# A fused attention and two-layer-MLP kernel: each step of a tile in a unit of its own

## What was changed

A tile's squares and root move from unit u+1 to u+2 and its turning to u+3 for every tile. The rounding of an output weight moves into the next unit, behind its activation. The turning stands ahead of the value products on TensorE; the rows of the last four chunks' gates are handled one to two units later, with GpSimd's share of them moved from ahead of the units into units 2 and 3; the first tiles' mask copy moves from GpSimd to ScalarE; six matmuls on constant data are added ahead of unit 0.

```diff
@@ -42,7 +42,7 @@
              + [(0, 0, f, 0, TB) for f in range(SPLIT, NF)]
              + [(b // 3, b, f, TB * (b % 3), TB) for b in range(1, 6) for f in range(NF)])
 UNITS = len(UNIT_LIST)
-COLS_UNIT = 5
+COLS_UNIT = 6
 ENDS = [max(u for u in range(UNITS) if UNIT_LIST[u][1] == b) + 1 for b in range(6)]
 B0, B1 = 3, 6
 PART1 = ENDS[B0 - 1]
@@ -51,9 +51,10 @@
 
 SCORE_AT = {1: 2, 3: 3, 8: 4, 11: 5, 13: 6, 15: 7, 18: 8, 21: 9, 24: 10, 27: 11}
 OWN_AT = {u + 1: t for u, t in SCORE_AT.items()}
-TURN_AT = {u + (3 if u < 14 else 2): t for u, t in SCORE_AT.items()}
+ROOT_AT = {u + 2: t for u, t in SCORE_AT.items()}
+TURN_AT = {u + 3: t for u, t in SCORE_AT.items()}
 EXP_AT = {u - 1: t for u, t in SCORE_AT.items()}
-BEFORE_COLS = B + sum(u < COLS_UNIT for u in TURN_AT)
+BEFORE_COLS = B + sum(u <= COLS_UNIT for u in TURN_AT)
 
 PREP_AT = dict(zip([0, 1, 2, 3, 4, 7, 9, 10, 12, 14], range(2, NF)))
 
@@ -70,7 +71,7 @@
 EARLY = 7
 KEPT = HALF + D
 
-WARM_START, WARM_ROWS, WARM_TURN = 12, 4, 6
+WARM_START, WARM_ROWS, WARM_TURN, WARM_X = 12, 4, 6, 6
 
 
 def updated(t):
@@ -211,8 +212,8 @@
         m_done, kl_own, kl_done, log_done, a_own, a_done, log_hi_done, log_lo_done, a_hi_done, a_lo_done, w_done = (
             sem(n) for n in ("m_done", "kl_own", "kl_done", "log_done", "a_own", "a_done", "log_hi_done",
                              "log_lo_done", "a_hi_done", "a_lo_done", "w_done"))
-        lhs_const, rhs_const, rhs_first, setup_pool, im_done, exps_done, cols_turned, cols_done, diag_done, rhs_own = (
-            sem(n) for n in ("lhs_const", "rhs_const", "rhs_first", "setup_pool", "im_done", "exps_done",
+        lhs_const, rhs_first, setup_pool, im_done, exps_done, cols_turned, cols_done, diag_done, rhs_own = (
+            sem(n) for n in ("lhs_const", "rhs_first", "setup_pool", "im_done", "exps_done",
                              "cols_turned", "cols_done", "diag_done", "rhs_own"))
         bank_done = [sem(f"bank_done{m}") for m in range(2)]
 
@@ -423,9 +424,6 @@
             pool.wait_ge(im_done, 1)
             pool.wait_ge(masks_in, 16)
             nc.gpsimd.tensor_copy(lhs[ROWS:P], mask_l).then_inc(lhs_const, 1)
-            nc.gpsimd.tensor_copy(rhs[1][ROWS:P], mask_r.unsqueeze(1).broadcast_to([P - ROWS, H, L])).then_inc(rhs_const, 1)
-            pool.wait_ge(lhs_const, 1)
-            pool.wait_ge(rhs_const, 1)
             less_m(1)
             keep_logs(1)
             root(0)
@@ -436,21 +434,22 @@
             ban_logs(2)
             weigh_v(1)
             rest_wo(1)
-            less_m(2)
-            keep_logs(2)
             for u in range(LAST_BLOCK):
-                if u in OWN_AT:
-                    root(OWN_AT[u])
+                if u in ROOT_AT:
+                    root(ROOT_AT[u])
                 if u in SCORE_AT:
                     t = SCORE_AT[u]
                     if t < NT - B:
                         decay_state(t)
                         weigh_v(t)
-                    if t + 1 < NT:
-                        ban_logs(t + 1)
                 for n in weight_steps(u)[1]:
                     rest_wo(n)
+                if u in SCORE_AT and SCORE_AT[u] + 1 < NT:
+                    ban_logs(SCORE_AT[u] + 1)
                 if u == 2:
+                    less_m(2)
+                    keep_logs(2)
+                if u == 3:
                     less_log(2)
 
 
@@ -463,9 +462,9 @@
             act.dma_start(ident, const[:, C_IDENT:C_BAN]).then_inc(ident_in, 16)
             act.dma_start(gain_col[:], gains).then_inc(gains_in, 16)
 
-            def first_masks():
+            def first_masks(t):
                 act.wait_ge(masks_in, 16)
-                nc.scalar.activation(rhs[0][ROWS:P], mask_r.unsqueeze(1).broadcast_to([P - ROWS, H, L]),
+                nc.scalar.activation(rhs[t][ROWS:P], mask_r.unsqueeze(1).broadcast_to([P - ROWS, H, L]),
                                      ACT.Copy).then_inc(rhs_first, 1)
 
             def early_exponential(t, g):
@@ -594,7 +593,8 @@
 
             round_logs()
             round_a()
-            first_masks()
+            first_masks(0)
+            first_masks(1)
             early_exponential(0, 0)
             early_exponential(0, 1)
             gate_exponentials(0)
@@ -606,35 +606,36 @@
             sum_squares(0)
             turn_root(0)
             sum_squares(1)
+            turn_root(1)
             round_x(0)
-            turn_root(1)
             round_wo(0)
             round_x(1)
             gate_exponentials(1)
             round_gv(1)
             round_wo(1)
             for u in range(UNITS):
+                gv, out = weight_steps(u)
                 activate(u)
+                if u in ROOT_AT:
+                    sum_squares(ROOT_AT[u])
                 if u in SCORE_AT:
                     exponential(SCORE_AT[u], 1)
+                if u in TURN_AT:
+                    round_x(TURN_AT[u])
+                if u == 5:
+                    gate_exponentials(2)
+                if u > 0:
+                    for n in weight_steps(u - 1)[1]:
+                        round_wo(n)
                 round_hidden(u)
-                if u in OWN_AT:
-                    sum_squares(OWN_AT[u])
-                gv, out = weight_steps(u)
                 for n in gv:
                     round_gv(n)
-                for n in out:
-                    round_wo(n)
-                if u in OWN_AT:
-                    turn_root(OWN_AT[u])
+                if u in ROOT_AT:
+                    turn_root(ROOT_AT[u])
                 if u in EXP_AT:
                     exponential(EXP_AT[u], 0)
                 if u in SCORE_AT:
                     gate_tanh(SCORE_AT[u])
-                if u == 3:
-                    gate_exponentials(2)
-                if u in TURN_AT:
-                    round_x(TURN_AT[u])
                 if u in ENDS:
                     e = ENDS.index(u)
                     if e < B0:
@@ -909,15 +910,18 @@
             rest_gv(0)
             rest_x(0)
             weight_rows(1)
-            stabiliser(2)
             rest_x(1)
             decays(1)
             rest_gv(1)
+            stabiliser(2)
             for u in range(UNITS):
                 if u < TANH_UNITS:
                     gate_hidden(u)
                 if u == 0:
+                    update_state(0)
                     take_columns(1)
+                if u == COLS_UNIT + 1:
+                    take_columns(2)
                 if u in OWN_AT:
                     combine(OWN_AT[u])
                     if OWN_AT[u] < NT - B:
@@ -925,29 +929,28 @@
                 value_hidden(u)
                 if u in SCORE_AT:
                     weigh_scores(SCORE_AT[u])
+                if u == 0:
+                    update_state(1)
                 rest_hidden(u)
+                if u in TURN_AT:
+                    rest_x(TURN_AT[u])
                 if u in OWN_AT:
                     normalise(OWN_AT[u])
                 gv, out = weight_steps(u)
                 for n in gv:
                     rest_gv(n)
-                if u == 0:
-                    update_state(0)
-                    update_state(1)
-                if u == 1:
+                if u == 3:
                     sum_logs(2)
-                if u == 3:
+                if u == 4:
                     weight_rows(2)
+                if u == 5:
                     decays(2)
-                if u == COLS_UNIT:
-                    take_columns(2)
-                if u in TURN_AT:
-                    rest_x(TURN_AT[u])
-                for n in out:
-                    if n == NF:
-                        dve.wait_ge(wo_ready, NF)
-                    if n >= NF:
-                        rest_wo(n)
+                if u > 0:
+                    for n in weight_steps(u - 1)[1]:
+                        if n == NF:
+                            dve.wait_ge(wo_ready, NF)
+                        if n >= NF:
+                            rest_wo(n)
                 if u in ENDS:
                     e = ENDS.index(u)
                     if e < B0:
@@ -1000,10 +1003,7 @@
             def first_exponents(t):
                 pe.wait_ge(lhs_const, 1)
                 pe.wait_ge(a_lo_done, 1)
-                if t == 0:
-                    pe.wait_ge(rhs_first, 1)
-                else:
-                    pe.wait_ge(rhs_const, 1)
+                pe.wait_ge(rhs_first, t + 1)
                 for g in range(2):
                     pe.wait_ge(rhs_own, 2 * t + g + 1)
                     exponents(t, g)
@@ -1168,6 +1168,7 @@
             turn_x(0)
             keep_clock_up(WARM_TURN, y_bank[:, 1])
             turn_x(1)
+            keep_clock_up(WARM_X, y_bank[:, 1])
             for u in range(UNITS):
                 gate_products(u)
                 if u == 0:
@@ -1182,15 +1183,15 @@
                     own_outputs(t, 0)
                     own_outputs(t, 1)
                     state_outputs(t).then_inc(att_out, 1)
+                if u in TURN_AT:
```

(7 more changed lines are left out.)

## What the kernel has to compute

```python
# mLSTM-like attention over S=768 steps, batch 2, 8 heads, head size 40:
m_new = max(f + m, i); C = exp(f+m-m_new)*C + exp(i-m_new)*outer(v, k); n likewise with k
y = sigmoid(o) * (C q) / max(|n q|, 1)
# 1536 tokens x 320 features, d_ff = 1536:
xn = y / sqrt(mean(y*y) + 1e-6) * rms_g
x  = (silu(xn @ w_gate) * (xn @ w_val)) @ w_out
out = (sigmoid(x @ w_gate2) * (x @ w_val2)) @ w_out2
```

## Where the time went without the edit

| what | value |
|---|---|
| time, median of 3 (lowest to highest) | 503.09 us (502.03 to 503.67) |
| profiled execution: its time / its span | 501.87 us / 499.7 us |
| TensorE busy | 471.7 us, 94% |
| VectorE busy | 232.4 us, 47% |
| ScalarE busy | 190.5 us, 38% |
| GpSimd busy | 73.0 us, 15% |
| mean granted clock of TensorE | 0.971 |
| spread of the logs of a tile, issue to landing, median | 4.1 us |

### One profiled run, no edit

One profiled execution on the slowest core, in us unless ns is written; L12 is line 12 of the kernel. 1 busy time (PEld: TensorE's weight loads), 2 busy tenths in 40 slices (PEclk: granted clock), 3 DMA queues, 4 the chain that ended last, 5 costly groups with the idle time before them and its releaser, 6 DMA issues.

```text
span 499.7 us, 7997 instructions
## 1 busy us (share of the span) xinstructions
PE 471.7 (94%) x3101; PEld 389.4 (78%) x3103; DVE 232.4 (47%) x452; ACT 190.5 (38%) x433; POOL 73.0 (15%) x116
## 2 busy tenths in 40 slices
PE   8887589889998999999999999999999999999996
PEld 4577589778777778788888888888888888888884
DVE  7866637566655555544655555222232222322222
ACT  5555414654353533524644555222222222221222
POOL 3693404543223020000000000000000000000000
PEclk9959979799999999999999999999999999999999
DMA  7573713523211130000133220000010000100001
GB/s 214 193 230 109 226 66 116 172 80 99 88 64 55 43 118 1 0 1 1 58 99 126 89 77 0 1 0 2 0 52 1 1 1 0 53 0 1 0 0 52
DMA packets 16516, 31.16 MB, mean 62 GB/s; under 512 B 2256, under 2 KB 10144, under 8 KB 16480
## 3 DMA queue, kind: packets, MB, share of 16 engines
q1 hardware_dynamic: 15968, 30.49, 19.5%
q10 hardware_dynamic: 512, 0.18, 0.2%
HBM read 28.65 MB, written 2.01 MB: 61 GB/s over the span
## 4 chain that ended last, share of the span: by engine, by line
PE 76%; issue 9%; DVE 6%; ACT 4%; POOL 3%; DMA 2%; DVEq 0%; ACTq 0%; POOLq 0%
PE gv_bank L1090 47%; PE y_bank L1141 6%; PE y_bank L1143 6%; PE y_bank L1142 6%; PE tail_bank L1149 3%; PE tail_bank L1150 3%; POOL logs L386 2%; PE att_bank L1035 2%; PE att_bank L1024 1%; ACT prob L483 1%; PE att_bank L1048 1%; DMA logs<-log_store 1%; DMA log_store<-log_row 1%; PE tail_bank L1075 1%; PE att_bank L1061 1%
## 5 line engine op out<-in xcount | busy, mean ns | idle before, releaser
L1090 PE MATMUL gv_bank<-x_hi,gv_split 128*128 128x512 f32 (+1 forms) x790 | 246.7, 381 | 11.6 <-DVE hid L845 7.7
L1090 PEld LDWEIGHTS gv_bank<-x_hi,gv_split 128*128 128x128 f32 x790 | 148.1, 193 | 41.6 <-issue 11.9
L1090 PE MATMUL gv_bank<-x_lo,gv_split 128*128 128x512 f32 (+1 forms) x474 | 176.8, 375 | 0.0
L552 ACT ACTIVATE hid_hi<-hid 128x512 fp32r<-128x512 f32 (+1 forms) x79 | 47.0, 595 | 158.3 <-DVE hid L858 90.5
L1090 PEld LDWEIGHTS gv_bank<-x_lo,gv_split 128*128 128x128 f32 x474 | 91.7, 193 | 14.7
L858 DVE TENSOR_TENSOR hid<-hid,gv_bank 128x512 f32<-128x512 f32 x48 | 33.0, 687 | 131.5 <-PE gv_bank L1090 131.5
L545 ACT ACTIVATE hid<-gv_bank 128x512 f32<-128x512 f32 (+1 forms) x79 | 44.0, 557 | 103.7 <-PE gv_bank L1090 103.7
L865 DVE TENSOR_TENSOR hid_lo<-hid,hid_hi 128x512 fp32r<-128x512 f32 (+1 forms) x79 | 54.3, 687 | 46.4 <-ACT hid_hi L552 46.4
L1141 PE MATMUL y_bank<-hid_hi,wo_split 128*128 128x512 f32 (+1 forms) x158 | 59.7, 378 | 1.6 <-DVE x_lo L878 1.3
L1142 PE MATMUL y_bank<-hid_lo,wo_split 128*128 128x512 f32 (+1 forms) x158 | 59.3, 375 | 0.0
L1143 PE MATMUL y_bank<-hid_hi,wo_split 128*128 128x512 f32 (+1 forms) x158 | 59.3, 375 | 0.0
(11 more groups left out here) (146 smaller groups left out, 383.9 us busy)
## 6 DMA issues: line engine op xcount, KB each, us to landing
gv_raw<-wgv SPq DMA_DIRECT2D x24, 384.0 KB, 3.1
logs<-log_store SPq DMA_DIRECT2D x10, 512.0 KB, 4.1
qk_sb<-qk SPq DMA_DIRECT2D x24, 160.0 KB
wo_raw<-wo SPq DMA_DIRECT2D x24, 160.0 KB, 3.0
v_sb<-v SPq DMA_DIRECT2D x12, 168.0 KB, 3.2
gate<-og SPq DMA_DIRECT2D x12, 160.0 KB, 2.2
k_sb<-k SPq DMA_DIRECT2D x10, 160.0 KB, 4.3
outT<-y_out SPq DMA_DIRECT2D x6, 256.0 KB, 2.0
```

What stands on the lines that cost most here:

```text
L552: nc.scalar.activation(hid_hi[j][:, 0:size], hid[j][:, 0:size], ACT.Copy).then_inc(hi_done, 1)
L1090: mm = pe.matmul(ps[:, 0:size], lhs, rhs, start=(i == 0), stop=(i == len(passes) - 1))
```

## Forecast, written ahead of the run

TensorE was taken to bound the kernel, busy 471.7 of 499.7 us. Gains of 5 + 5 + 2 + 5.3 less 8 + 2 lost gave net 7 to 8 us, and some 3 us more: about 492.5 us, range 483 to 501 us.

## On the chip

Slower: a run takes 1.1% more time than it did.

The changed kernel takes 507.65 us (median of four, 506.59 to 513.52) against 503.21 us before (median of four; the 503.09 us of the table ahead is of three of these): a ratio of 1.0112, 95% interval 1.0058 to 1.0167. It is slower by about 4.4 us by the medians, 5.6 us by the ratio.

What follows compares the result with a forecast made beforehand.

Steps and rivals of the forecast that it cites:

- The output weight: GpSimd's late gate rows stand behind a weight ScalarE rounds a unit later; units 3 and 4 wait, priced within the stalls.
- two stalls: Units 3 and 4, waiting for the last chunks' gate rows on GpSimd: about 4 us each, 8 us lost.
- The gains: Terms of 5 + 5 + 2 + 5.3 us, and some 3 us more from steps such as first states taken earlier.
- the turned tiles: Tiles 7 and 11, turned just ahead of the unit that needs them: about 1 us of wait each, 2 us lost.
- The gain of 5 us by held clock from 23 to 37 us: Six added matmuls fill TensorE's gap at 20 to 22 us; if the clock then holds, 5 us gained.
- The later squares: Squares and root a unit later: 5 of 7.7 us of waits for gated hidden values gained, plus 2 us of half clock.
- The wait for the turned gates: TensorE's wait of 5.3 us ahead of the turned gates goes from its place: 5.3 us gained.
- The way to the other side: New stalls in units 3 and 4 drop the clock for 15 us, early clock not kept: 507 us; slower had chance 0.12.

## Review

### Why the prediction was wrong

The main cause of the slowdown is the order of GpSimd's work. The change lets ScalarE round an output weight one unit later, but GpSimd still takes that weight's remainder at the old place, ahead of the root and the weighted values of the tile. It works in order, so it waits for the rounding, 67.9 us in all instead of 22.2 us, and TensorE and ScalarE wait for what stands behind: TensorE 10.0 us in three waits, the longest 7.5 us, for the weighted values (the values by their weights, which it sums into the state). With nothing changed but GpSimd's remainder moved one unit later as well, the kernel took 492.88 us where the changed one took 507.65 us (0.9785 and 1.0112 of the kernel before); with the rounding put back in its own unit instead, 497.77 us (0.9878). The second cost is the late gate rows, some 5 us. The forecast was 492.5 us, with a range of 483 to 501 us.

Point by point:

- *The output weight was seen, and priced at one place only.* The prediction named it as what the gate rows stand behind in units 3 and 4. The step that failed was to stop there: the same wait stands ahead of the roots and the weighted values of tiles 2 to 7, up to unit 15. The sum held 8 us for two stalls, for rows and weight together, and nothing for the rest. Measured by the ratios, the late weight costs 12 us (10 us by the medians, 507.65 less 497.77) and the late rows 5 us. Between two versions with early rows that differ in the weight's rounding alone (505.39 and 491.65 us) the profiles part by 7.9 us from unit 3 to 7 and by 5.4 us from unit 7 to 16, where the forecast had nothing.
- *The gains were put too high as well.* The sum had 20.3 us of them, less 2 us for the turned tiles. With both losses taken out, rows early and the weight in its own unit, the kernel took 491.65 us, ratio 0.9785, 11 us less than before. So even 492.5 us, the forecast with 8 us of stalls in it, is about what the change gives without them.
- *The stalls by the late gate rows were right in mechanism and too small in size, as they stand in the changed kernel.* Two of about 4 us were forecast; the first is a wait of 7.5 us for the weighted values, the second waits of 3.4 us for the gated hidden values and 2.2 us for the root. TensorE did 2.5 us of work in the ten from 45 to 55 us, and 4.3 us in the ten from 65 to 75 us, where the clock of the second five was 0.52. Taken alone, the late rows cost 5 to 6 us: in the kernel before they made 510.04 us (ratio 1.0124), and put early again in the version with the rounding in its own unit they brought 497.77 to 491.65 us. The forecast of 8 us would have covered the rows; it did not cover the late weight ahead of them.
- *The gain of 5 us by held clock from 23 to 37 us did not come.* The six added matmuls fill the gap ahead of unit 0, but the next gap follows at once: TensorE worked 0.26 us of the two from 24 to 26 us, waiting 2.6 us for the weighted values of tile 1, and the granted clock was 0.50 from 26 to 36 us. Added alone to the kernel before, these matmuls gave 502.20 us, a ratio of 0.9992 (0.9955 to 1.0029). The step was wrong to take the first idle stretch for the only one. The second gap does not always cost the clock: with GpSimd's remainder moved along, TensorE waited 1.96 us there and the clock stayed at 1.00 until 55 us, while with the rows early and the late weight it waited 1.23 us and the clock fell to 0.50. What decides it is open; the length of this wait does not.
- *The later squares were right in kind and put too high in time.* Alone they gave 499.89 us, ratio 0.9943 (0.9909 to 0.9977), and cut the wait for the gated hidden values from 7.7 to 2.4 us, as forecast; but that is 3 to 4 us of time where the sum had 5 and 2. The waits for tiles turned just ahead of their unit were foreseen at 1 us each. In the changed kernel they measured 1.5 and 1.1 us, as foreseen; in the kernel with the later squares alone 1.9 us each, and with tiles 7 to 11 left as they were that kernel took 496.46 us (0.9863).
- *The wait for the turned gates went, but not by its move.* It fell from 5.3 to 1.1 us. It fell as well, to 0.8 us, when the gates stayed in unit 5 and only the squares were later. And the version with early rows and the weight in its own unit took 492.31 us with the gates turned in unit 5 and 491.65 us with them in unit 6. So no run shows a gain by this move, for which the sum held 5.3 us.
- *The way to the other side* that was named, with 507 us, was stalls in units 3 and 4 that drop the clock for 15 us, and an early clock that isn't kept. Both happened: the mean granted clock from 50 to 90 us was 0.71 where it had been 0.91. That the number comes within 1 us of the 507.65 us is in part luck, since it too has nothing for the late weight behind unit 4. Slower was given a chance of 0.12.

Put together by the ratios: the later squares bring 3 us, the steps that were not taken apart 8 us more; the late rows take 5 us and the late weight 12 us, and between 5 and 6 us of loss remain. The chain runs over measured versions, so that it closes is no test of it.

### What to carry to other kernels

When a step moves on one engine, follow every engine that consumes it: an engine that works in order waits at the old place, and all that stands behind is late, however little it has to do with the step (GpSimd was 14% busy here and set the pace). Price such a wait at each unit where the pattern repeats, not only where it was first seen; the trace of the feeding engine shows what stands behind each wait. And look for the next gap before counting the gain of matmuls that fill one: here the clock held over the filled gap, was lost at the next in most versions, and the time did not move (0.9992).

### What the runs showed of the hardware

VectorE's subtractions are slowed while GpSimd works on the gate rows. In the changed kernel (VectorE's timeline):

```profile
43.08 0.68 DVE L829 TENSOR_TENSOR gv_split<-gv_raw,gv_split 128x512 fp32r<-128x512 f32 x1
...
46.58 1.74 DVE L829 TENSOR_TENSOR gv_split<-gv_raw,gv_split 128x512 fp32r<-128x512 f32 x1
48.25 1.48 DVE L831 TENSOR_TENSOR gv_split<-gv_raw,w_tail 128x256 fp32r<-128x256 f32 x1
```

The 128x512 instruction takes 0.68 us at 43.08 us, when GpSimd is idle, and 1.74 us at 46.58 us, beside GpSimd's passes of 1.43 and 1.70 us. The 128x256 one right behind each takes 0.42 us at 43.68 us and 1.48 us at 48.25 us. The Trainium skill, in "GPSIMD Engine Reference", Specifications, says that GpSimd's interfaces to SBUF are shared with VectorE and that they contend with instructions of two SBUF inputs. The trace agrees; a pass moved under VectorE's work costs VectorE too.
